# Attention lead of a fused attention and expert kernel: two sets of key buffers, and copies, sums and splits placed anew

### Which function is being tuned?

```
q, k, v: (4, 8, 576, 64)         # batch, heads, sequence, head size
scores = q @ k.T / 8 + slope[h] * -|i - j|, masked to 0 <= i - j < 128
attn   = softmax(scores);  x = attn @ v  -> (2304, 512)
p   = domain_probs / sum(domain_probs)
out = sum over e of p[:, e] * (relu(x @ w1[e]) @ w2[e])     # 4 experts, 512 -> 1024 -> 512
logits = out @ phi;  d = softmax over rows;  c = softmax over the 32 slots
slot_out = relu((d.T @ out) @ m2w1) @ m2w2;  result = c @ slot_out
```

### Which lines change?

- q, k and v get a fourth buffer, so that both w = 0 and w = 1 have two sets (by n % 2) in the lead; the loads are issued in another order, probabilities and w2 after those of n = 3.
- VectorE copies every pT of the lead; in the lead 1e-9 is added to the row sums, and their reciprocals are taken, for two steps at a time (on odd steps).
- GpSimd's four w1 sums, four x differences and w1 remainders in the lead are spread over several iterations.
- w2's split, one part of w1's and the probabilities move behind the lead; fewer filler transposes (keep_warm) follow the first scores.

```diff
+                q_odd_b, k_odd_b = sb("q_odd_b", [P, S]), sb("k_odd_b", [P, S])
+                v_odd_b = sb("v_odd_b", [P, LAST_TILE + 1, P])
...
-        FILL = {0: 4, 1: 12, 2: 8, 3: 8, 4: 6, 5: 4}
+        FILL = {0: 4, 1: 4, 2: 4, 3: 4, 4: 4, 5: 4}
+        DVE_MORE = (LEAD + 1) // 2
...
+        def two_steps(n, a, lead):
+            if not lead or place(n, a) == LEAD - 1:
+                return 1
+            return 2 if a % 2 else 0
...
         def buf_of(p, n, w):
-            return 2 if w else n % 2 if p == 0 else 0
+            if p == 0:
+                return 2 * w + n % 2
+            return 2 * w
...
+            v_load(0, 1, 0)
+            qk_load(0, 1, 1)
             w1_load(0, 0, 0)
-            v_load(0, 1, 0)
-            sp.dma_start(prob[:, :, :], probs.rearrange("(t p) e -> p t e", p=P)).then_inc(s_pin, 16)
-            w2_load(0, 0, 0)
-            for n in range(1, KD + 1):
-                p, f = n // KD, (n + 1) // KD
-                if n < KD:
-                    sp.wait_ge(s_sc, FROM + freed_a(f, n + 1))
-                    qk_load(f, n + 1, 0)
-                sp.wait_ge(s_sc, FROM + place(n, 0))
+            v_load(0, 1, 1)
+            for n in range(2, KD + 1):
+                p = n // KD
+                sp.wait_ge(s_sc, FROM + freed_a(p, n))
+                qk_load(p, n, 0)
+                sp.wait_ge(s_sc, FROM + place(n - 1, 0))
                 qk_load(p, n, 1)
...
+                sp.wait_ge(s_pv, FROM + place(n - 1, 0))
+                v_load(p, n, 1)
+                if n == 2:
                     w1_load(0, 0, 1)
+                if n == 3:
+                    sp.dma_start(prob[:, :, :], probs.rearrange("(t p) e -> p t e", p=P)).then_inc(s_pin, 16)
+                    w2_load(0, 0, 0)
...
# GpSimd
-                if v == 8:
-                    w1_rest(0, 0, 0, 0)
-                    pool.wait_ge(s_w1lo, 1)
-                    pool.sem_inc(s_w1lo, 1)
+                if v in (8, 10):
+                    w1_rest_half(0, 0, 0, (v - 8) // 2)
                 if v == 14:
                     pool.wait_ge(s_oc, FROM + 4)
-                    combine_x(0, slice(0, 1), 0)
-                if v == 16:
-                    w1_sums(0, 0, 1)
-                if v == 18:
-                    w1_rest(0, 0, 1, 0)
+                if 14 <= v < 18:
+                    combine_x(0, slice(0, 1), 0, [v - 14])
+                if 18 <= v < 22:
+                    w1_sums(0, 0, 1, [v - 18])
+                if v in (23, 25):
+                    w1_rest_half(0, 0, 1, (v - 23) // 2)
...
# ScalarE
+                if two_steps(n, a, lead) == 0:
+                    return
                 act.wait_ge(s_exp, FROM + place(n, a) + 1)
-                act.activation(rsum[:, a, :], rsum[:, a, :], ACT.Copy, bias=1e-9).then_inc(s_rplus, 1)
+                sums = rsum[:, a + 1 - two_steps(n, a, lead):a + 1, :]
+                act.activation(sums, sums, ACT.Copy, bias=1e-9).then_inc(s_rplus, two_steps(n, a, lead))
...
-                j = v + LEAD_T
-                if 0 <= j < LEAD and j % 2 == 0:
-                    pT_copy(*step(j), True)
...
-                if v == 9:
-                    w2_hi_part(0, 0, 0)
...
-                if v == 18:
-                    w1_hi_part(0, 0, 1, 1)
...
+            w1_hi_part(0, 0, 1, 1)
+            w2_hi_part(0, 0, 0)
             plain_hi(0)
...
# VectorE
-                if v == 12:
-                    probabilities()
...
-                if 0 <= j < LEAD and j % 2 == 1:
+                if 0 <= j < LEAD:
                     pT_copy(*step(j), True)
...
-                if v == 11:
-                    w2_rest(0, 0, 0)
...
+            w2_rest(0, 0, 0)
             plain_rest(0)
...
             for n in T_ORDER[1:]:
                 x_rest(0, n)
+            probabilities()
```

More of the change, by code:

```diff
@@ L158, in build @@
             pr = [sb(f"pr{i}", [P, 2, BAND]) for i in range(PR[0])]
-            q_sb = [sb("q_a", [P, S]), q_odd, sb("q_b", [P, S])]
-            k_sb = [sb("k_a", [P, S]), k_odd, sb("k_b", [P, S])]
-            v_sb = [sb("v_a", [P, LAST_TILE + 1, P]), v_odd, sb("v_b", [P, LAST_TILE + 1, P])]
+            q_sb = [sb("q_a", [P, S]), q_odd, sb("q_b", [P, S]), q_odd_b]
+            k_sb = [sb("k_a", [P, S]), k_odd, sb("k_b", [P, S]), k_odd_b]
+            v_sb = [sb("v_a", [P, LAST_TILE + 1, P]), v_odd, sb("v_b", [P, LAST_TILE + 1, P]), v_odd_b]
             xt = sb("xt", [P, 4, 2, TB])
@@ L230, in build @@
         s_p = sem("s_p")
-        s_qk = [sem(f"s_qk{i}") for i in range(3)]
-        s_v = [sem(f"s_v{i}") for i in range(3)]
+        s_qk = [sem(f"s_qk{i}") for i in range(4)]
+        s_v = [sem(f"s_v{i}") for i in range(4)]
         s_sc = sem("s_sc")
@@ L344, in buf_of @@
         def buf_of(p, n, w):
-            return 2 if w else n % 2 if p == 0 else 0
+            if p == 0:
+                return 2 * w + n % 2
+            return 2 * w
         def loads_of(p, n, w):
-            return n + 1 if w else n // 2 + 1 if p == 0 else n - 1
+            return n // 2 + 1 if p == 0 else n - 1
         def column(p, w, t):
@@ L549, in _ @@
             v_load(0, 0, 1)
+            v_load(0, 1, 0)
+            qk_load(0, 1, 1)
             w1_load(0, 0, 0)
-            v_load(0, 1, 0)
-            sp.dma_start(prob[:, :, :], probs.rearrange("(t p) e -> p t e", p=P)).then_inc(s_pin, 16)
-            w2_load(0, 0, 0)
-            for n in range(1, KD + 1):
-                p, f = n // KD, (n + 1) // KD
-                if n < KD:
-                    sp.wait_ge(s_sc, FROM + freed_a(f, n + 1))
-                    qk_load(f, n + 1, 0)
-                sp.wait_ge(s_sc, FROM + place(n, 0))
-                qk_load(p, n, 1)
-                if n == 1:
-                    w1_load(0, 0, 1)
[L563 to L567, removed]
+            v_load(0, 1, 1)
[4 more added lines that the diff above has]
+                sp.wait_ge(s_sc, FROM + place(n - 1, 0))
+                qk_load(p, n, 1)
+                sp.wait_ge(s_pv, FROM + freed_a(p, n))
+                v_load(p, n, 0)
+                sp.wait_ge(s_pv, FROM + place(n - 1, 0))
+                v_load(p, n, 1)
+                if n == 2:
+                    w1_load(0, 0, 1)
+                if n == 3:
+                    sp.dma_start(prob[:, :, :], probs.rearrange("(t p) e -> p t e", p=P)).then_inc(s_pin, 16)
+                    w2_load(0, 0, 0)
             def attention_loads(p, n, w):
@@ L662, in norm, with w1_sums @@
                                    ALU.mult).then_inc(s_norm, 1)
-            def w1_sums(p, e, u):
+            def w1_sums(p, e, u, js=range(4)):
                 i = u % 2
@@ L670, in w1_sums @@
                 s1, s2, s3, s4 = [w1_sum[i][:, j, :, :] for j in range(4)]
[L671 to L676, removed]
+                if 0 in js:
+                    pool.tensor_tensor(s1, a21, a22, ALU.add).then_inc(s_wsum, 1)
+                if 1 in js:
+                    pool.tensor_tensor(s3, a11, a21, ALU.subtract).then_inc(s_wsum, 1)
+                if 2 in js:
+                    pool.wait_ge(s_wsum, 4 * U + 1)
+                    pool.tensor_tensor(s2, s1, a11, ALU.subtract).then_inc(s_wsum, 1)
+                if 3 in js:
+                    pool.wait_ge(s_wsum, 4 * U + 3)
+                    pool.tensor_tensor(s4, a12, s2, ALU.subtract).then_inc(s_wsum, 1)
             def w1_rest(p, e, u, part):
@@ L690, in w1_rest, with w1_rest_half @@
                                    ALU.subtract).then_inc(s_w1lo, 1)
+            def w1_rest_half(p, e, u, half):
+                i, ks = u % 2, slice(2 * half, 2 * half + 2)
+                pool.wait_ge(s_w1hi, 2 if u == 0 else 3)
+                pool.wait_ge(s_wsum, 4 * u + 4)
+                ins = pool.tensor_tensor(w1_lo[i][:, ks, :], w1_raw[i][:, ks, :], w1_hi[i][:, ks, :].bitcast(F32),
+                                         ALU.subtract)
+                if half == 1:
+                    ins.then_inc(s_w1lo, 2 - u)
             def hid_rest(p, e, u, j):
@@ L697, in hid_rest, with combine_x @@
                                    ALU.subtract).then_inc(s_lop, 1)
-            def combine_x(p, kk, n):
-                for j, (out_, x, y) in enumerate(COMBS):
+            def combine_x(p, kk, n, js=range(4)):
+                for j in js:
+                    out_, x, y = COMBS[j]
                     if j >= 2:
@@ L773, in _ @@
                 if p == PASSES - 1:
-                    pool.wait_ge(s_td, PASSES * KD * (ATT // 2))
+                    pool.wait_ge(s_td, PASSES * KD * (ATT // 2) + DVE_MORE)
                     pool.wait_ge(s_pv, FROM + PASSES * STEPS)
@@ L796, in _ @@
         def _(act):
-            for s_x in (s_exp, s_oc, s_rplus):
+            for s_x in (s_exp, s_oc, s_rplus, s_ta):
                 act.sem_inc(s_x, FROM)
@@ L1035, in _ @@
             dve.memset(banks[QS:P, 2:5, :], 0.0).then_inc(s_zrow, 1)
-            for b in range(3):
+            for b in range(4):
```

(32 more changed lines are left out.)

### Where does the old version spend its time?

How to read it: one execution, slowest core, us unless ns; L and a number is a source line. 1 busy time by engine, 2 the same in 40 slices (tenths; PEclk the granted TensorE clock), 3 DMA queues, 4 the chain that set the end, 5 groups by cost and what they waited for, 6 DMA issues and landing times.

```text
span 982.5 us, 18547 instructions
## 1 busy us (share of the span) xinstructions
PE 950.7 (97%) x6077; PEld 789.1 (80%) x6077; DVE 569.1 (58%) x1100; ACT 464.7 (47%) x1023; POOL 639.3 (65%) x570
## 2 busy tenths in 40 slices
PE   8889999999999999999999999999999999999995
PEld 6568888888888888888888888878888988897532
DVE  4645565565565685565565565765665656556602
ACT  5865544544544664544454454553443444332312
POOL 4776667667669797666666667897867676651000
PEclk9999999999999999999999999999999999999998
DMA  8634314213323223223223221127212222137996
GB/s 255 189 94 133 90 47 128 89 52 124 89 64 112 90 63 115 91 66 109 89 73 102 89 85 45 43 89 301 86 43 85 58 70 83 46 112 283 355 385 236
DMA packets 86420, 116.92 MB, mean 119 GB/s; under 512 B 6224, under 2 KB 56912, under 8 KB 86368
## 3 DMA queue, kind: packets, MB, share of 16 engines
q1 hardware_dynamic: 84752, 109.89, 34.3%
q0 software_dynamic: 1616, 6.36, 1.7%
HBM read 111.51 MB, written 4.72 MB: 118 GB/s over the span
## 4 chain that ended last, share of the span: by engine, by line
PE 82%; POOL 8%; DVE 4%; issue 3%; ACT 1%; DMA 1%; SPq 0%; DVEq 0%; POOLq 0%; ACTq 0%
PE banks L1452 36%; PE banks L1433 31%; PE banks L1376 3%; PE banks L1328 2%; POOL h_lo L696 2%; PE banks L1617 1%; PE banks L1590 1%; PE banks L1350 1%; PE banks L1309 1%; DVE w_lo L1109 1%; POOL ws_lo L687 1%; POOL w_lo L687 1%; POOL xt L705 1%; PE banks L1397 1%; PE banks L1352 1%
## 5 line engine op out<-in xcount | busy, mean ns | idle before, releaser
L1137 DVE SCALAR_TENSOR_TENSOR acc<-banks,prob,acc 128x512 f32<-128x512 f32 x288 | 215.5, 748 | 191.0 <-PE banks L1452 190.7
L1452 PE MATMUL banks<-w_hi,h_lo 128*128 128x512 f32 x576 | 228.2, 396 | 0.0
L1452 PE MATMUL banks<-w_hi,h_hi 128*128 128x512 f32 x576 | 226.1, 393 | 1.8 <-POOL h_lo L696 1.8
L1452 PE MATMUL banks<-w_lo,h_hi 128*128 128x512 f32 x576 | 227.4, 395 | 0.0
L696 POOL TENSOR_TENSOR h_lo<-c,h_hi 128x384 fp32r<-128x384 f32 x141 | 148.8, 1070 | 102.8 <-ACT c L893 102.8
L891 ACT ACTIVATE h_hi<-c 128x384 fp32r<-128x384 f32 x141 | 73.2, 519 | 152.7 <-PE banks L1452 95.6
L687 POOL TENSOR_TENSOR ws_lo<-w_sum,ws_hi 128x1024 fp32r<-128x1024 f32 x47 | 115.5, 2457 | 41.6 <-ACT ws_hi L867 41.3
L1433 PE MATMUL banks<-xT_hi,ws_hi 128*128 128x384 f32 x376 | 128.4, 341 | 1.5 <-POOL ws_lo L687 1.5
L1452 PEld LDWEIGHTS banks<-w_hi,h_lo 128*128 128x128 f32 x576 | 107.9, 187 | 23.0
L1433 PE MATMUL banks<-xT_lo,ws_hi 128*128 128x384 f32 x376 | 126.4, 336 | 0.0
L1433 PE MATMUL banks<-xT_hi,ws_lo 128*128 128x384 f32 x376 | 126.1, 335 | 0.0
(11 more groups left out here) (180 smaller groups left out, 1602.8 us busy)
## 6 DMA issues: line engine op xcount, KB each, us to landing
w_raw<-w SPq DMA_DIRECT2D x96, 512.0 KB, 4.1
slot_w<-m2w SPq DMA_DIRECT2D x4, 2048.0 KB, 11.4
v_b<-v_n SPq DMA_DIRECT2D x24, 256.0 KB, 5.4
slot_early<-m2w POOLq DMA_DIRECT2D x3, 2048.0 KB, 13.6
slot_early<-m2w SPq DMA_DIRECT2D x3, 2048.0 KB, 12.0
v_a<-v_n SPq DMA_DIRECT2D x20, 256.0 KB, 5.3
q_b<-q_t SPq DMA_DIRECT2D x12, 288.0 KB, 4.6
k_b<-k_t SPq DMA_DIRECT2D x12, 288.0 KB, 5.4
```

Of the source, the lines that this page charges most:

```text
L1137: dve.scalar_tensor_tensor(acc[:, tile, :], ps_y[tt % 2][:, :], prob[:, tile, bass.ds(e, 1)], acc[:, tile, :], ALU.mult, ALU.add).then_inc ...
L1452: ins = pe.matmul(ps_y[tt % 2][:, :], hh[:, f, tt * P:(tt + 1) * P], wp[u % 2][:, f, :], start=m == 0, stop=m == 3 * FT - 1)
```

### How long did it take before?

| | |
|---|---|
| median of 3 runs | 983.49 us (982.71 to 983.68) |
| profiled execution | 984.29 us, span 982.5 us |
| mean granted TensorE clock | 0.996 of full |
| TensorE matmul busy | 950.7 us, 97% |
| GpSimd busy | 639.3 us, 65% |
| VectorE busy | 569.1 us, 58% |
| ScalarE busy | 464.7 us, 47% |

### What did the forecast say?

Taken as bounds: TensorE up to about 28 us, GpSimd from 40.74 us, TensorE in the untouched expert stage. 2 + 2 + 2 less about 1.5 gave about 4.5 us off 983.49: 979.0 us, range 976.0 to 983.0.

### Did it help?

Run time went down by 0.69%.

The changed kernel took 977.05 us (median of 5 runs, 976.04 to 979.93); the kernel before took 983.49 us (median of 5 runs, 982.52 to 986.24). Its ratio to the kernel before is 0.9931, with a 95% interval of 0.9913 to 0.9948: faster by 0.7%, some 6 to 7 us.

What follows compares the result with a forecast made beforehand.

Steps and rivals of the forecast that it cites:

- three gains of about 2 us each: In the lead: 2 us from the key buffers, 2 from w2's split and the probabilities moved out, 2 from fewer fillers.
- less 1.5 us: Deduction from the summed gains for the fill latency of the first steps, the pairing of steps and the probabilities.
- The middle of the lead: Step 16's key wait goes, 2 us of real delay; w2's split and probabilities leave VectorE's queue, up to 2.4 us.
- The fillers, 2 us: Early lead, after the first scores: eighteen fewer filler transposes give 2 to 3 us, partly taken back by fill latency.
- GpSimd from 40 us on, "moves earlier rather than shrinks": Lead from 40.74 us: GpSimd ends every wait; spreading its sums removes no work, so the stretch only moves earlier.
- VectorE with all copies still fits: Lead: VectorE gets 14 more copies, some 9 us more work, less 2.4 us moved out and half the reciprocals; fits.
- Nearly all at 687 ns: Lead, VectorE: the claimed time of each of nearly all 14 added copies, some 9 us together.
- The probabilities may hold the first expert unit by up to 1 us: Behind the lead: the probabilities, about 1.4 us of VectorE, may delay the first expert unit by up to 1 us.
- The way to the other side: Early lead: fewer fillers lower TensorE's clock, VectorE delays scores; 27 steps cost 6.8 us, giving 986 us; slower chance 0.06.

### Why was the prediction right on the time and wrong on how the parts add up?

The forecast was 979.0 us (976.0 to 983.0), faster with a chance of 0.80, from a sum of three gains of about 2 us each, less 1.5 us. The measured time is 977.05 us, 0.7% below the kernel before.

**The main cause.** No single part is the cause. The gain comes from taking away, all together, the holds (work or waits ahead of the next step's work) that stood in different engines' queues between about 28 and 60 us: the wait for the shared key buffer, w2's split and the probabilities, and GpSimd's side work in blocks. In the two traces GpSimd's scalings show where it comes in: the eighth ends 1.0 us earlier, that of step 17 5.3 us (36.88 for 42.14 us), the last one 7.6 us (54.20 for 61.78 us). With the second key buffers alone in the old kernel nothing was gained (983.88 us, ratio 0.9999). With one part taken out of the changed kernel most of the gain was lost, whichever of three it was: w2's split and the probabilities back in the lead, 983.07 us; GpSimd's work in uncut blocks, 981.76 us; one set of key buffers, 983.15 us. By their ratios these three lose 5.4, 4.4 and 4.4 us of 6.8; with the fillers (2.5 us) and the copies (1.3 us) the losses add to 18 us. The terms of a sum would have to add to 6.8.

With one key set it was busy 1.91 of 4 us between 30 and 34 us and ran at 0.50 from about 34 to 40; with w2's split in the lead 1.15 of 4 us between 34 and 38, at 0.50 to about 44.5; with GpSimd's blocks none from 41.6 to 44.1, at 0.50 to about 50. Of the ten executions with one key set, the two at a mean granted clock of 0.996 took 977.2 and 978.4 us, and those at 0.991 to 0.993 took 982.3 to 984.4 us: so by these times the wait itself costs about 1 us and the lower clock behind it about 5. The Trainium skill, in "TensorE: Matmul & The Clock Gate", section "What's actually happening", says that the gate knows two levels and goes by how busy the engine has just been; the stretches at 1.00 and 0.50 agree, with intermediate means only in windows that hold the step between them. Not every thin stretch has this after it: with GpSimd's work in blocks TensorE was busy 2.21 of 4 us from 28 to 32 us, with the copies by turns 2.08 of 4 us from 50 to 54 us, and the clock stayed at 1.00, while in the kernel before it fell after 2.41 of 4 us (38 to 42 us). Nor does the lower clock cost anything where another engine sets the pace: the kernel before, which GpSimd holds from 40 us on, took 983.75 to 986.26 us at a mean clock of 0.991 and 984.07 to 984.47 us at 0.996. How much of each loss is the hold and how much the clock was not separated for the other parts.

**Step by step.**

- *The middle of the lead, 2 us for the key buffers and 2 us for w2's split and the probabilities.* These were added as if each would be gained by itself. They stood side by side. TensorE itself stood idle for the keys 1.2 us in the kernel before. When only the key wait went, the mask of step 16 came 1.24 us earlier (34.89 us) and VectorE then waited for ScalarE until 36.74 us, since ScalarE had w2's other half in its queue. The w2 remainder started at 36.83 us instead of 36.81. The chain of the kernel before had named the key load there because it came last, by little. With both gone, and the rest of the change, the scaling of step 17 ends 5.3 us earlier.
- *The fillers, 2 us.* Right in size: with them put back the scalings of the first 18 steps come 1.5 to 1.9 us later. The whole kernel took 980.46 us, 2.5 us more by the ratios, but that has in it a later key load for which TensorE waited 2.6 us. The first scaling comes later after the change (10.21 for 8.44 us), since an even step waits for its partner; nothing is left of this loss at the eighth, which ends 1.0 us earlier.
- *GpSimd from 40 us on, "moves earlier rather than shrinks".* Wrong, on two counts. From the start of the scaling of step 16 to the end of the last one it took 21.04 us before (40.74 to 61.78) and 18.72 us after (35.48 to 54.20). The difference of 2.3 us is w1's remainder, 2.37 us long, which stood ahead of five scalings (at 53.77 us) and now stands behind the last one (54.17 us). And how the work is cut matters though GpSimd is full either way: with the four differences in one block TensorE had nothing for 2.5 us and then lost its clock, and the last scaling ended at 57.46 us. (That run also put the w1 remainder ahead of five scalings again, so its 4.4 us are the price of both.)
- *VectorE with all copies still fits.* Right: it is 8.1 to 8.7 of 10 us busy. With the copies by ScalarE and VectorE by turns again the kernel took 978.62 us, 1.3 us more by the ratios and about 2 us at equal clock, so taking them from ScalarE even gained a little. "Nearly all at 687 ns" was too many: 10 of the 14 copies take that, 4 take about 415 ns.
- *The probabilities may hold the first expert unit by up to 1 us.* Right in kind, too small: the stretch from the plain products to the first unit's later product grew from 13.48 to 15.07 us, by 1.6 us, and with the probabilities put ahead of the last copy it was 13.49 us again.
- *The way to the other side: the clock falls in the early lead for want of fillers.* It didn't; the granted clock is 1.00 in every 10 us window up to 50 us. It falls later, from 52 to 59 us of the profiled execution, after TensorE was busy only 1.96 of 4 us (48 to 52 us); its longest wait there was 1.3 us, for GpSimd. Nine products then take 3.18 us instead of 1.76. That is where the lead's gain shrinks: the last scaling ends 7.6 us earlier, the last product with v 5.4 us earlier (8.8 us lie between the two here, 6.6 us in the kernel before and in the run with GpSimd's work in blocks, both at full clock there), and after the probabilities' 1.6 us the expert stage stands 3.8 us earlier. The executions at a mean clock of 0.997 show the change better: 976.04 to 977.05 us.

So the total came out right with some luck. The terms of the middle were taken to be separate gains when they were one gain with several locks on it; their sum with the fillers, 4.5 to 6 us, still fits the 5.3 us by which the scaling of step 17 moved. Behind it the sum left out two things that went opposite ways: the w1 remainder moved behind the last scaling (2.3 us gained) and the lower clock from 52 us on (2.2 us lost in the profiled execution; the executions at a mean clock of 0.997, which have no trace, probably lost less). The forecast of 4.5 us lies 2.3 us under the measured 6.8 and at the 4.4 us between the two profiled executions.

Left open: which two or three parts would be enough together; only the key buffers were tried alone. Also why the same kernel loses its clock in some executions and not in others.

### What carries over to other kernels?

Several engines that feed one another through in-order queues hide each other's holds: a wait on the chain may have another one right behind it (here the w2 remainder started at 36.81 us with the key wait and at 36.83 us without), so before adding the prices of two waits, look for what the next engine's queue would wait for once the first is gone. Undo parts one by one from the finished change as well as adding them one by one: here the key buffers were worth nothing alone and 4.4 us in company. And where TensorE is fed by short steps, price a hold like those of 2.1 to 2.5 us here with the stretch at half clock that may follow it, and cut side work on the feeding engine into pieces that each stand behind a step, the last of them behind all steps.

### What did the hardware show that was not expected?

- A gap in TensorE's work of 2 to 3 us was followed by some 6 us at a granted clock of 0.50 in the three runs named above, and by 3.4 us (47.9 to 51.2 us) in the run with the fillers back; in the changed kernel itself the clock was 0.50 from about 52 to 59 us behind a wait of 1.3 us. In the kernel before there is such a stretch too (granted clock 0.83 on average from 40 to 50 us), at a time when GpSimd held every step anyway.
- VectorE's w2 remainder took 1.20 us in the kernel before and 3.30 us in the kernel after, where it meets GpSimd's ws remainder (the remainder of w1's sums). The last line is of the kernel before:

```profile
61.60 3.30 DVE L1140 TENSOR_TENSOR w_lo<-w_raw,w_hi 128x1024 fp32r<-128x1024 f32 x1
...
61.45 2.36 POOL L706 TENSOR_TENSOR ws_lo<-w_sum,ws_hi 128x1024 fp32r<-128x1024 f32 x1
...
36.97 1.73 POOL L660 TENSOR_TENSOR pr<-pr,rinv 128x384 f32<-128x384 f32 x1 [1.23 <-DVE rinv L1077]
```

GpSimd's instruction starts first and ends at 63.81 us; VectorE's ends at 64.90 us, 1.1 us later, nearly as long as it takes undisturbed. The Trainium skill, in "SBUF — State Buffer", section "Who interferes with whom", says that a VectorE instruction with two SBUF inputs contends with a GpSimd instruction that reads SBUF; this trace agrees, with 2.1 us more for VectorE and nothing for GpSimd (2.36 us in both kernels). It cost nothing here: VectorE was idle again for 1.52 us before 68.96 us, and TensorE had plain products to 68.41 us. In the kernel before VectorE's remainder started first, at 36.81 us, and took its 1.20 us; there GpSimd's scaling took 1.73 us, where others of its shape take 0.83.
